# Results into other banks, the next pair's scores directly behind them, and a pair's transposes ahead of the layer norm's in steps 1 to 3

**Trace summary.** How to read it: one execution, slowest core, us unless ns; L and a number is a source line. 1 busy time by engine, 2 the same in 40 slices (tenths; PEclk the granted TensorE clock), 3 DMA queues, 4 the chain that set the end, 5 groups by cost and what they waited for, 6 DMA issues and landing times.

```text
span 684.6 us, 12761 instructions
## 1 busy us (share of the span) xinstructions
PE 674.1 (98%) x4767; PEld 599.0 (88%) x4767; DVE 436.3 (64%) x828; ACT 404.1 (59%) x849; POOL 205.8 (30%) x301
## 2 busy tenths in 40 slices
PE   7899999999999999999999999999999999999998
PEld 4677889889889899999899988999889999889986
DVE  6889875664662323357787779965665676555563
ACT  4678865655564656466656666655444766444544
POOL 6998854553523465402112231400000000000000
PEclk9999999999999999999999999999999999999999
DMA  8963331321100000535534445343222336332202
GB/s 289 313 183 122 108 105 43 123 81 69 35 1 1 1 1 1 184 139 212 189 138 152 179 162 214 122 187 109 109 108 107 119 124 240 143 115 107 108 2 92
DMA packets 18446, 82.78 MB, mean 121 GB/s; under 512 B 1872, under 2 KB 5968, under 8 KB 15056
## 3 DMA queue, kind: packets, MB, share of 16 engines
q1 hardware_dynamic: 18384, 81.96, 34.1%
HBM read 62.56 MB, written 19.40 MB: 120 GB/s over the span
## 4 chain that ended last, share of the span: by engine, by line
PE 92%; DVE 3%; POOL 2%; issue 1%; ACT 1%; POOLq 0%; ACTq 0%; DVEq 0%
PE ps L1633 29%; PE ps L1610 26%; PE ps L1497 15%; PE ps L1466 12%; PE ps L1481 2%; PE ps L1438 1%; PE ps L1376 1%; PE ps L1388 1%; PE ps L1424 1%; PE ps L1413 1%; PE ps L1506 1%; PE ps L1398 1%; DVE soft L1095 1%; DVE pr L1099 0%; DVE w_split L1156 0%
## 5 line engine op out<-in xcount | busy, mean ns | idle before, releaser
L1610 PE MATMUL ps<-y_parts,w_parts 128*128 128x384 f32 x1008 | 184.7, 336 | 0.0
L1610 PEld LDWEIGHTS ps<-y_parts,w_parts 128*128 128x128 f32 x1008 | 177.2, 188 | 3.8 <-ACT part L949 0.2
L1633 PE MATMUL ps<-wo,g_hi 128*128 128x512 f32 x576 | 178.2, 390 | 0.0
L1633 PEld LDWEIGHTS ps<-wo,g_hi 128*128 128x128 f32 x576 | 107.5, 188 | 20.6
L1633 PE MATMUL ps<-wo,g_lo 128*128 128x512 f32 x288 | 113.0, 392 | 0.0
L1282 DVE TENSOR_TENSOR h<-ps,part 128x384 f32<-128x384 f32 x72 | 40.0, 555 | 99.8 <-PE ps L1610 99.5
L1497 PE MATMUL ps<-ln_hi,w_split 128*128 128x384 f32 x384 | 103.2, 339 | 0.0
L949 ACT ACTIVATE part<-ps 128x384 f32<-128x384 f32 x72 | 35.2, 489 | 70.8 <-PE ps L1610 70.8
L1466 PE MATMUL ps<-w_split,x_hi 128*128 128x512 f32 x288 | 73.1, 396 | 0.6 <-DVE xT L1150 0.5
L1497 PEld LDWEIGHTS ps<-ln_hi,w_split 128*128 128x128 f32 x384 | 69.8, 188 | 0.2
L1497 PE MATMUL ps<-ln_lo,w_split 128*128 128x384 f32 x192 | 64.3, 335 | 0.0
(11 more groups left out here) (114 smaller groups left out, 950.0 us busy)
## 6 DMA issues: line engine op xcount, KB each, us to landing
w_parts<-w_kept SPq DMA_DIRECT2D x16, 1792.0 KB, 7.4
w_kept<-w_parts SPq DMA_DIRECT2D x8, 1792.0 KB, 6.7
qk_in<-in_qk SPq DMA_DIRECT2D x16, 586.0 KB, 4.6
vblk<-in_v_blocks SPq DMA_DIRECT2D x16, 384.0 KB, 5.4
v<-in_v_rows SPq DMA_DIRECT2D x16, 288.0 KB
result<-o_sb SPq DMA_DIRECT2D x18, 256.0 KB, 6.0
xT<-in_w_in SPq DMA_DIRECT2D x8, 512.0 KB, 8.0
raw_wo<-in_w_out SPq DMA_DIRECT2D x8, 512.0 KB, 8.9
```

The lines of the kernel that those rows point to most:

```text
L1610: last = nc.tensor.matmul(product_ps(s, k), w[:, m, a, c, :], y_parts[:, n, b, c, :], start=(not adds and c == 0 and m == 0 and n == 0), s ...
L1633: last = nc.tensor.matmul(o_ps(tile), g[n][:, t * P:(t + 1) * P], wo[:, p, w, f, :], start=(first and m == 0), stop=(done and m == 2))
```

**Old kernel.**

| what | value |
|---|---|
| time, median of 3 | 686.27 us (685.71 to 686.37) |
| the profiled execution: its time, its span | 686.41 us, 684.6 us |
| TensorE (PE) busy in the span | 674.1 us, 98% |
| VectorE, ScalarE, GpSimd busy | 436.3, 404.1, 205.8 us |
| PE busy in 45 to 59, 59 to 73, 73 to 88 us | 13.61 of 14, 13.79 of 14, 14.72 of 15 us |
| VectorE busy in the same stretches | 12.11, 12.74, 13.64 us |
| PE busy from 103 to 660 us | without idle time |
| granted clock in every stretch | 1.00 |
| the hidden product starts, steps 0 to 5 | 37.80, 48.50, 60.19, 71.56, 82.88, 98.14 us |

**Task.**

```python
def _attn_ref(q, k, v):                      # q, k, v: (4, 8, 576, 64)
    q_d = q.reshape(B, H, Sd, 4, D).mean(axis=3)      # k_d, v_d alike, Sd = 144
    out_up = np.repeat(sm_attn(q_d, k_d, v_d), 4, axis=2)
    mask = np.abs(pos[:, None] - pos[None, :]) < 4
    scores = np.where(mask, scale * np.matmul(q, k.transpose(0, 1, 3, 2)), -1000000000.0)
    ...
    return out_up + np.matmul(attn, v)

def _moe_ref(x, w_in, w_out, g_ln):          # x: (2304, 512), w_in: (512, 1024)
    h = x @ w_in
    solu = h * softmax(h)
    ln = (solu - mu) / np.sqrt(var + 1e-06) * g_ln
    return ln @ w_out

def _moe2_ref(x, w_in, w_out):               # w_in: (512, 2048)
    h = x @ w_in
    return (h * np.cos(h)) @ w_out
```

**Modification.** From pair 4 on, the local results go to banks 2 and 3 and the coarse results to bank 0 (before: 0 and 1, and 2). The next pair's scores (banks 0 and 1) then wait for ScalarE's copy of the coarse results, and its group scores (bank 2) for VectorE's adds. On TensorE both are issued in the step before: the scores directly behind the results, the second half of the layer norm's transposes behind them, and then the group scores; with two chunks of the down product, they now stand ahead of the second. In steps 1 to 3 the pair's transposes come ahead of the first half of the layer norm's, on ScalarE the copies too, and the second half of the layer norm goes to bank 7. VectorE adds the band ahead of the group maximum, and the results always ahead of the second half of the layer norm.

```diff
@@ -243,6 +243,7 @@
         ps = ctx.enter_context(nc.psum_tensor("ps", [P, 8, 512], F32))
 
 
+
         def pair_banks(i):
             return 4 if i < FRONT and i % 2 else 0
 
@@ -250,7 +251,7 @@
             return ps[:, pair_banks(i):pair_banks(i) + 2, 0:SLOTS * KEYS]
 
         def o_ps_pair(i, bank, at, count):
-            return ps[:, pair_banks(i) + bank, at:at + count]
+            return ps[:, pair_banks(i) + (bank if i < FRONT else (2, 3, 0)[bank]), at:at + count]
 
         def g_ps(i):
             return ps[0:2 * GQ, pair_banks(i) + 2, 0:G // GQ * G].rearrange("p (c g) -> p c g", g=G)
@@ -276,7 +277,9 @@
             return ps[:, first:first + 2, :]
 
         def lnT_ps(t, half):
-            return ps[:, 2 if half and t >= FREE - 1 else 6, :]
+
+            second = 7 if t < FRONT - 1 else 2 if t >= FREE - 1 else 6
+            return ps[:, second if half else 6, :]
 
         def x2_ps(g, c):
             return ps[:, 3 if g >= GROUPS // 2 and c % 2 else 7, 0:GTOK]
@@ -901,7 +904,7 @@
                 if t == 0:
                     split_out1(0)
                     split_out1(1)
-                if t:
+                if t and (i is None or chunks):
                     split_ln(t - 1, 0)
                 if i is None:
                     hidden_exp(t)
@@ -915,16 +918,14 @@
                         copy_probsT(i, x)
                     squares(t)
                     copy_x2(*chunks[0])
-                    if len(chunks) == 2:
-                        split_ln(t - 1, 1)
-                        copy_group_out(i)
-                    else:
-                        copy_group_out(i)
-                        split_ln(t - 1, 1)
+                    copy_group_out(i)
+                    split_ln(t - 1, 1)
                     normalise(t)
                 else:
                     for x in t_order(i):
                         copy_probsT(i, x)
+                    if t:
+                        split_ln(t - 1, 0)
                     copy_group_out(i)
                     hidden_exp(t)
                     if t + 1 < FRONT:
@@ -1081,15 +1082,20 @@
 
         @block.vector
         def _(dve):
+            def add_band(i):
+                n = i % 2
+                dve.wait_ge(scores_ready, i + 1)
+                dve.wait_ge(prT_ready, 4 * (i - 1))
+                scores = s_ps(i).rearrange("p b (s k) -> p b s k", k=KEYS)
+                nc.vector.tensor_tensor(pr[n][:], scores, band_bf[:].unsqueeze(1).broadcast_to([P, 2, SLOTS, KEYS]),
+                                        ALU.add).then_inc(banded, 1)
+
             def local_shift(i):
                 n = i % 2
                 dve.wait_ge(scores_ready, i + 1)
                 peak = soft[n][:, lmax].rearrange("p (b s) -> p b s", b=2)
                 scores = s_ps(i).rearrange("p b (s k) -> p b s k", k=KEYS)
                 if i >= BANDED:
-                    dve.wait_ge(prT_ready, 4 * (i - 1))
-                    nc.vector.tensor_tensor(pr[n][:], scores, band_bf[:].unsqueeze(1).broadcast_to([P, 2, SLOTS, KEYS]),
-                                            ALU.add).then_inc(banded, 1)
                     dve.wait_ge(banded, i - BANDED + 1)
                     scores = pr[n][:]
                 nc.vector.tensor_reduce(peak, scores, AX_X, ALU.max).then_inc(max_ready, 1)
@@ -1236,6 +1242,8 @@
                 i = pair_of(t)
                 chunks = chunks_of(t)
                 if i is not None and i > FRONT:
+                    if i >= BANDED:
+                        add_band(i)
                     group_max(i)
                     local_shift(i)
                 if 0 < t <= FRONT:
@@ -1251,12 +1259,10 @@
                     split_out1(2 * t)
                     add_scales(i)
                 times_hidden(t)
-                if i is not None and len(chunks) == 1:
+                if i is not None and chunks:
                     add_scales(i)
                 if t >= FRONT:
                     split_ln(t - 1, 1)
-                if i is not None and len(chunks) == 2:
-                    add_scales(i)
 
             split_ln(TILES - 1, 0)
             split_ln(TILES - 1, 1)
@@ -1364,7 +1370,10 @@
             def scores(i):
                 n, was = i % 2, before_in_banks(i)
 
-                need(pe, out_added, 3 * (was + 1))
+                if i > FRONT:
+                    pe.wait_ge(gout_copied, i)
+                else:
+                    need(pe, out_added, 3 * (was + 1))
                 for h in range(2 if i < BANDED else 0):
                     nc.tensor.matmul(s_ps(i)[:, h, :], ident_bf[:], band_bf[:].rearrange("p s k -> p (s k)"),
                                      start=True, stop=False)
@@ -1383,7 +1392,10 @@
                 n, was = i % 2, before_in_banks(i)
                 pe.wait_ge(q_summed, 2 * i + 2)
                 pe.wait_ge(k_summed, i + 1)
-                need(pe, gout_copied, was + 1)
+                if i > FRONT:
+                    pe.wait_ge(out_added, 3 * i)
+                else:
+                    need(pe, gout_copied, was + 1)
                 for c in range(G // GQ):
                     last = nc.tensor.matmul(g_ps(i)[:, c, :], qgT[n][:, c, :], kgT[n][:], start=True, stop=True)
                 last.then_inc(gscores_ready, 1)
@@ -1474,9 +1486,14 @@
                 if t == 0:
                     pe.wait_ge(gout_copied, FRONT)
                 if t == FREE - 1 and half:
-                    pe.wait_ge(gout_copied, PAIRS)
-
-                need(pe, ln_lo_ready, 2 * t - 1 if t >= FREE and not half else 2 * t if t >= FREE - 1 else 2 * t + half)
+                    pe.wait_ge(out_added, 3 * PAIRS)
+
+                if t < FRONT - 1:
+                    need(pe, ln_lo_ready, 2 * t - 1 + half)
+                elif t == FRONT - 1 and not half:
+                    pe.wait_ge(ln_lo_ready, 2 * t - 1)
+                else:
+                    need(pe, ln_lo_ready, 2 * t - 1 if t >= FREE and not half else 2 * t if t >= FREE - 1 else 2 * t + half)
                 for f in range(4 * half, 4 * half + 4):
                     last = nc.tensor.transpose(lnT_ps(t, half)[:, (f % 4) * P:(f % 4 + 1) * P],
                                                u[r][:, f * P:(f + 1) * P], ident[:])
@@ -1489,7 +1506,7 @@
                     pe.wait_ge(w1_ready[1], FC1)
                     pe.wait_ge(prT_copied, 4 * FRONT)
                 if g == GROUPS // 2 and c == 1:
-                    pe.wait_ge(prT_copied, 4 * PAIRS)
+                    pe.wait_ge(out_added, 3 * PAIRS)
                 at = KC * g + c
                 need(pe, x2_copied, at if at <= KC * (GROUPS // 2) else at - 1)
                 for f in some:
@@ -1549,21 +1566,22 @@
                 i = pair_of(t)
                 chunks = chunks_of(t)
                 if i is not None:
-                    if i > FRONT:
-                        group_scores(i)
-                        scores(i)
                     hidden(t)
-                    if t:
+                    if chunks:
                         transpose_ln(t - 1, 0)
                     for x in t_order(i):
                         transpose_probs(i, x)
+                    if t and not chunks:
+                        transpose_ln(t - 1, 0)
                     for g, c in chunks[:1]:
                         down(g, c)
-                    if len(chunks) == 2:
+                    results(i)
+                    if i + 1 < PAIRS:
+                        scores(i + 1)
+                    if t:
                         transpose_ln(t - 1, 1)
-                    results(i)
-                    if t and len(chunks) < 2:
-                        transpose_ln(t - 1, 1)
+                    if i + 1 < PAIRS:
+                        group_scores(i + 1)
                     for g, c in chunks[1:]:
                         down(g, c)
                 else:
```

**After the run.** The kernel needs nearly the same time, 0.13% less.

The changed kernel takes 685.06 us (684.29 to 686.89), the kernel before in the same comparison 685.95 us: a ratio of 0.9987, 95% interval 0.9981 to 0.9993. It is faster by 0.13%, 0.9 us.

What follows compares the result with a forecast made beforehand. TensorE, nearly without idle time, sets the time in steps 0 to 11. From 686.27 us, 0.25 us (first gain) and 0.6 us (second) are taken off: 685.4 us, range 684.4 to 686.4.

Steps and rivals of the forecast that it cites:

- first gain: TensorE, steps 1 to 3: transposes fill idle time before the coarse results; some 1.3 us gained, 0.1 to 0.4 us kept.
- second gain: TensorE: scores directly behind 64x64 results remove one shape change, perhaps two; 0.7 to 1.2 us over 8 steps, counted 0.6.
- The new waits should be met: Scores on coarse-results copy, group scores on adds: met, as VectorE needs 0.9 us and TensorE has 1.2 us other work.
- VectorE's chain would keep its pitch: VectorE, step 2: it waits about 0.89 us for the layer norm's hi half instead of the results; pitch stays.
- the step that named the place: At step 4 VectorE's last multiplication of the probabilities ends at 89.56 us, and TensorE, come earlier, waits for it.

**Why the prediction was right in its sum, and where it was not.**

The forecast was 685.4 us, from a first gain of 0.25 us and a second of 0.6 us; measured are 685.06 us, 0.9 us under the kernel before. That the sum fits so well is partly luck: the first gain was nothing, the second was more than twice what was counted, and a wait that was not foreseen took back most of the difference.

**The main cause: the next pair's scores stand directly behind the results.** Both run as 64x64 tiles on TensorE. From the coarse results to the hidden product a step with one chunk of the down product took 3.55 us and takes 3.33 us. The kernel with all of the change but the layer norm's transposes put between results and scores takes 3.53 us: this order is worth 0.20 of the 0.22 us, and the new banks, the new waits and the scores ahead of the group scores together 0.02 us; the banks are what lets the scores start this early. Of the 0.20 us, 0.15 us lie in results and scores themselves, which take 1.43 us side by side and 1.58 us apart. The first scores start 0.63 us behind the start of the local results, before the last of those is issued, where the next work of another shape started 0.84 us behind it. The Trainium skill's page "TensorEngine Tiling (Array Packing)" says under "Key Properties" that a change of the tiling mode, not of the tile alone, drains TensorE. The trace agrees: in step 2 of the changed kernel the scores begin with the band's product in a 128x128 tile, and with the same banks and the same order it starts 0.84 us behind the start of the results (67.98 to 68.82 us), as before.

**The second gain, fewer changes of shape on TensorE, was put at 0.09 to 0.15 us in each of 8 steps, and counted as 0.6 us to leave room for new waits.** The mechanism holds, the size was off: 0.22 us in five steps with one chunk and 0.14 us in two with two chunks (12.13 us became 11.99 us from the start of step 5's first chunk to the next hidden product), 1.4 us in seven steps, 4 to 10. Behind the two steps with two chunks the hidden product itself took 0.1 us less as well. In step 3, the eighth, the gain is lost, since VectorE holds the next hidden product. The price of one change had been read from one place, the group scores ahead of the scores, 0.83 against 0.74 us. But the old order changed between 64x64 tiles and others three times from the results to the hidden product (behind the results, and on both sides of the scores), and the new order does so once. Two changes went, where the forecast counted on one and called the second possible.

**"The new waits should be met": they were met, but for one in step 3, and another one came.** The scores' wait for ScalarE's copy cost nothing that the trace shows, and the group scores waited for VectorE's adds once, 0.39 us in step 3, where the hidden product would have waited next. But the prediction did not follow the probabilities on VectorE in steps 5 to 11. The layer norm's second half now comes later from TensorE, VectorE sat idle 0.91 us for it ahead of the band, and in five steps the transposes of the probabilities came 0.12 us late, and what follows them another 0.06 us. With the band moved ahead of that wait the five steps took 0.77 us less and the kernel 684.13 us. So steps 4 to 11 gained 0.93 us: 1.4 us from the order, 0.2 us from the hidden product behind the second chunks, 0.1 us from a shorter wait for the probabilities in step 4, less some 0.8 us for the late probabilities.

**The first gain, some 1.3 us ahead of step 4 of which 0.1 to 0.4 us was to be kept, was nothing.** It was to come from the pair's transposes moved ahead of the layer norm's in steps 1 to 3, which fill TensorE's wait for ScalarE's copies. That VectorE's chain would keep its pitch was right: steps 1 to 3 took 34.38 us before and 34.36 us after. But the step that named the place failed. The prediction let TensorE run ahead until the probabilities of step 4 stop it. In fact it is stopped in every step, at the hidden product, by VectorE's multiplication by the hidden values, which reads the banks that this product writes: in step 2 that multiplication ends at 71.45 us and the product starts at 71.50 us. In step 4 TensorE had nothing to bring along; its 0.32 us are 0.22 us from the order and most of the rest from a shorter wait for the probabilities.

And this move was not neutral. With it taken back and the rest of the change kept, steps 1 to 3 took 34.13 us: the rest of the change was worth 0.25 us there too, and the move gave it back, since it puts the layer norm's copy behind four others on ScalarE, and VectorE's subtraction, weight split, adds and multiplication all stand behind that copy. VectorE waited 1.08 us for it in step 2. The times alone, 684.81 and 685.06 us, do not resolve this; three kernels with the same steps 1 to 3 differ by 0.05 us in them. With VectorE's weight split cut to 16 columns, steps 1 to 3 took 33.12 us with the whole change and 33.85 us with the move taken back: the move does save TensorE 0.7 us in three steps, and perhaps more, once VectorE has less to do.

**What to carry to other kernels.**

Where TensorE is full, the order of its small pieces is a cost of its own, here 0.2 us a step: put work of the same tile shape side by side, and choose the banks so that the second piece may start before the first has been read out.

Before filling an engine's gap, look at what each engine does behind it: here a gap of 0.2 us in front of the coarse results was filled, and the hidden product behind them waited 0.4 us for the engine that frees its banks. And when a piece moves later, look for the engines that take its result in order: what stands behind it there, and needs it not, can go ahead of it.

**What was not expected of the hardware.**

Scores that follow results in 64x64 tiles overlap them: in step 4 the first scores start at 95.83 us, and the last results, which stand ahead of them in the program, at 95.88 us. The two write different banks from different inputs. Timeline of TensorE after:

```profile
95.20 0.84 PE L1450 MATMUL ps<-prT,vblk 64*64 64x58 f32 x37
95.83 0.27 PE L1385 MATMUL ps<-qk_in 64*64 64x64 f32 x1
95.83 0.21 PE L1450 MATMUL ps<-prT,vblk 64*64 64x54 f32 x1
...
95.88 0.23 PE L1450 MATMUL ps<-prT,vblk 64*64 64x54 f32 x2
```

The profile counts all of this stretch as busy, before and after, so none of the 0.22 us a step shows as idle time of TensorE's matmuls: only the pitch of the starts, and in part the waits of the weight loads, tell it.
